# Attention, MLP and token mixing on one core: another order for the head of the kernel (fillers, transposes, epsilon, loads, weight splits)

**Profile.** One profiled execution on the slowest core, in us unless ns is written; L12 is line 12 of the kernel. 1 busy time (PEld: TensorE's weight loads), 2 busy tenths in 40 slices (PEclk: granted clock), 3 DMA queues, 4 the chain that ended last, 5 costly groups with the idle time before them and its releaser, 6 DMA issues.

```text
span 558.7 us, 8824 instructions
## 1 busy us (share of the span) xinstructions
PE 550.2 (98%) x3500; PEld 495.0 (89%) x3500; DVE 252.7 (45%) x629; ACT 162.9 (29%) x423; POOL 184.8 (33%) x167
## 2 busy tenths in 40 slices
PE   9999999999999999999999999999999999999997
PEld 8888788888788888998889998898799999999997
DVE  6666754756546544222222322355865653104034
ACT  4354543542544432111011110345444331000010
POOL 6588000000000000398000510033499796361500
DMA  6725332231211000033200110000032222422102
GB/s 179 241 100 172 95 127 92 91 87 44 87 45 53 12 0 1 1 107 121 75 0 1 56 29 0 1 0 1 1 85 58 56 70 88 127 86 88 54 15 99
DMA packets 24810, 36.96 MB, mean 66 GB/s; under 512 B 2240, under 2 KB 17600, under 8 KB 24768
## 3 DMA queue, kind: packets, MB, share of 16 engines
q1 hardware_dynamic: 24768, 36.38, 21.0%
HBM read 33.23 MB, written 3.15 MB: 65 GB/s over the span
## 4 chain that ended last, share of the span: by engine, by line
PE 95%; DVE 3%; ACT 1%; issue 1%; DVEq 0%; ACTq 0%
PE bank L1406 18%; PE bank L854 12%; PE bank L837 12%; PE bank L1063 12%; PE bank L1081 11%; PE bank L1276 6%; PE bank L1429 6%; PE bank L518 4%; PE bank L488 4%; PE bank L503 3%; PE bank L865 3%; PE bank L1412 1%; PE bank L1285 1%; PE bank L785 1%; PE bank L528 1%
## 5 line engine op out<-in xcount | busy, mean ns | idle before, releaser
L837 PE MATMUL bank<-xnT,w1h 128*128 128x256 f32 x384 | 73.8, 291 | 0.0
L1406 PE MATMUL bank<-ring_h,z_hi 128*128 128x384 f32 x192 | 65.8, 343 | 0.0
L1063 PE MATMUL bank<-xnT,w1h 128*128 128x384 f32 x256 | 65.2, 335 | 0.0
L837 PEld LDWEIGHTS bank<-xnT,w1h 128*128 128x128 f32 x384 | 59.6, 190 | 5.9 <-issue 5.0
L1406 PE MATMUL bank<-ring_h,z_lo 128*128 128x384 f32 x192 | 64.4, 335 | 0.0
L1406 PE MATMUL bank<-ring_l,z_hi 128*128 128x384 f32 x192 | 64.1, 334 | 0.0
L467 ACT ACTIVATE sp_buf<-sp_buf,row_max 128x256 f32<-128x256 f32 (+1 forms) x96 | 46.0, 482 | 38.8 <-DVE row_max L416 38.8
L1192 POOL TENSOR_TENSOR trig<-x,trig 128x512 f32<-128x512 f32 x24 | 32.8, 1386 | 68.3 <-ACT trig L1232 68.3
L776 POOL TENSOR_TENSOR rstd<-rtmp,minus_half 128x2 f32<-128x2 f32 x6 | 4.2, 696 | 154.3 <-DVE rtmp L747 154.3
L837 PE MATMUL bank<-xnT,w1l 128*128 128x256 f32 x192 | 54.1, 282 | 0.0
L1179 POOL TENSOR_TENSOR ring_l<-raw,ring_h 128x768 fp32r<-128x768 f32 x24 | 47.2, 1968 | 2.0
(11 more groups left out here) (115 smaller groups left out, 1139.2 us busy)
## 6 DMA issues: line engine op xcount, KB each, us to landing
raw<-wtokT SPq DMA_DIRECT2D x24, 384.0 KB, 3.2
raw<-w SPq DMA_DIRECT2D x8, 1024.0 KB, 5.4
v_sb<-vwin SPq DMA_DIRECT2D x16, 256.0 KB, 2.6
k_sb<-kcols SPq DMA_DIRECT2D x16, 200.0 KB, 3.2
q_sb<-qT SPq DMA_DIRECT2D x24, 128.0 KB, 2.6
outT<-out_sb SPq DMA_DIRECT2D x16, 192.0 KB, 1.9
v_sb<-vwin SPq DMA_DIRECT2D x8, 192.0 KB, 2.7
k_sb<-kcols SPq DMA_DIRECT2D x8, 136.0 KB, 3.1
```

Of the source, the lines that this page charges most:

```text
L837: last = nc.tensor.matmul(bank_of(n)[:, 0:AN], wt[q][:, d, f * P:(f + 1) * P], xnT[:, AT * c:AT * c + AT, low, d, :], start=(d == 0 and m ...
L1063: last = nc.tensor.matmul(h_bank[f % 2][:, 0:CN], wt[slot][:, d, fs], tokens(low, d), start=first, stop=(d == DC - 1 and wt is w1l))
L1406: last = nc.tensor.matmul(bank, zt[b][:, s, r, ds], wt[j % RING][:, r, :], start=(s == 0 and r == 0 and m == 0), stop=False)
```

**Timings so far.**

- median of 3 runs: 560.72 us (560.48 to 560.81)
- profiled execution, its own time: 560.55 us
- its span, first to last instruction: 558.7 us
- PE busy / weight loads: 98% / 89% of the span
- DVE, ACT, POOL busy: 45%, 29%, 33%
- granted TensorE clock, mean: 1.000
- first MLP product starts: 33.39 us into the span

**Computes.**

```
scores = q k^T / 8 + bias(head, distance)       8 heads of 64; keys: the first n_global = 8 and the last n_local = 96
a      = exp(scores - rowmax);  a = a / (sum(a) + 1e-9)
x      = a v                                     heads side by side
x      = x + relu(layernorm(x) * g @ w_ch1) @ w_ch2          512 -> 2048 -> 512
theta  = x @ w_theta;  zr, zi = x cos(theta), x sin(theta)
u      = x + w_tok_r zr + w_tok_i zi;            out = u + relu(u @ w_ch)
```

**Change tried.**

1. `WARM` gets seven numbers with the sum 32 (8, 2, 1, 2, 3, 2, 14) for eleven with the sum 70.
2. `transpose_probs(k + 1)` and `transpose_back(k)` are issued right behind `attend(k)`, with no filler between; `scores(3)` moves behind `transpose_back(0)`, `scores(4)` from ahead of `attend(3)` to behind `transpose_back(3)`.
3. `den` becomes a ring of four blocks with two numbers for each row sum, the second one preset to 1e-9; `invert_den` adds both with one `tensor_reduce` into a new tile `inv` in place of the `tensor_scalar`.
4. Loads: raw piece 0 goes ahead of `load_v(3)` and `load_qk(4)`, and `load_v(3)` ahead of `load_qk(4)`.
5. Splits of piece 0: ACT makes the high parts of chunks 2 and 3 (`first_highs`, between the last tile copy and `copy_attnT(3)`); POOL makes chunks 0 and 1 whole, `norm_root(0)`, the low part of chunk 2, then waits for both tiles of `xn`, and makes the low part of chunk 3.
6. `xn` is signalled tile by tile; the first transposes of `xn` run tile by tile (`transpose_first_xn`), into four PSUM banks for three.
7. ACT evaluates one exponential of a single column first of all.

```
-WARM = (16, 4, 3, 3, 2, 4, 3, 4, 3, 3, 25)
+WARM = (8, 2, 1, 2, 3, 2, 14)
...
             for c in cs:
+                if j == 0 and c >= 2:
+                    eng.wait_ge(first_high, c - 1)
+                else:
...
+        def first_highs(act):
+            act.wait_ge(raw_loaded[0], 16)
+            for c in range(2, DC):
+                nc.scalar.activation(w1h[0][:, c, :], raw[:, 0, c, :], ACT.Copy).then_inc(first_high, 1)
...
             load_v(2)
+            load_raw(sp, 0)
+            load_v(3)
             load_qk(4)
-            load_raw(sp, 0)
             sp.dma_start(g_col[:, :], g_ln).then_inc(gain_loaded, 16)
-            load_v(3)
...
+            nc.vector.memset(den[:, :, :, :], DEN_EPS).then_inc(fill_ready, 1)
...
-            nc.vector.tensor_scalar(dens, dens, DEN_EPS, None, ALU.add).then_inc(den_step, 1)
+            if k >= DENS:
+                dve.wait_ge(x_written, k - DENS + 1)
+            nc.vector.tensor_reduce(dens, den[:, r:r + AT, :, :], mybir.AxisListType.X,
+                                    ALU.add).then_inc(den_step, 1)
...
-            return turn_bank[n % 3]
+            return banks[2] if n == DC - 1 else turn_bank[n % 3]
...
-            split_raw(pool, 0)
+            split_raw(pool, 0, (0, 1))
             norm_root(pool, 0)
-            pool.wait_ge(norm.xn_ready, 1)
+            split_raw(pool, 0, (2,))
+            pool.wait_ge(norm.xn_ready, AT)
+            split_raw(pool, 0, (3,))
...
+        def transpose_first_xn(pe):
+            for u in range(AT):
+                pe.wait_ge(norm.xn_ready, u + 1)
+                for d in range(DC):
+                    last = nc.tensor.transpose(bank_of(d)[:, u * P:(u + 1) * P], xn[:, u, d * P:(d + 1) * P],
+                                               ident[:, :])
...
             attend(pe, 0)
+            transpose_probs(pe, 1)
+            transpose_back(pe, 0)
             scores(pe, 3)
             keep_busy(WARM[3])
-            transpose_probs(pe, 1)
-            transpose_back(pe, 0)
-            keep_busy(WARM[4])
             attend(pe, 1)
-            keep_busy(WARM[5])
             transpose_probs(pe, 2)
             transpose_back(pe, 1)
-            keep_busy(WARM[6])
+            keep_busy(WARM[4])
             attend(pe, 2)
-            keep_busy(WARM[7])
             transpose_probs(pe, 3)
             transpose_back(pe, 2)
+            attend(pe, 3)
+            keep_busy(WARM[5], banks[5])
+            transpose_back(pe, 3)
             scores(pe, 4)
-            keep_busy(WARM[8])
-            attend(pe, 3)
-            keep_busy(WARM[9], banks[5])
-            transpose_back(pe, 3)
-            keep_busy(WARM[10], banks[5])
-            for d in range(DC):
-                transpose_xn(pe, 0, d)
+            keep_busy(WARM[6], banks[5])
+            transpose_first_xn(pe)
...
             copy_first_probsT(act, 3)
+            first_highs(act)
             copy_attnT(act, 3)
...
+                act.wait_ge(cols_ready, 1)
+                nc.scalar.activation(rstd[:, 0:1], half_pi[:, :], ACT.Exp)
+                act.wait_ge(fill_ready, 2)
                 general_scalar(act)
```

More of the change, by code:

```diff
@@ L46 @@
 SLOTS = 3
+DENS = 4
 DC = DM // P
@@ L114, in program @@
         over = sb("over", [P, 1], I32)[0]
-        den = sb("den", [P, BATCH * UNITS, 2])[0]
+        den = sb("den", [P, DENS * AT, 2, 2])[0]
+        inv = sb("inv", [P, DENS * AT, 2])[0]
         row_max = sb("row_max", [P, BATCH * UNITS, 2])[0]
@@ L185, in program @@
         raw_loaded = [sem(f"raw_loaded{s}") for s in range(2)]
-        raw_high, w_split = sem("raw_high"), sem("w_split")
+        raw_high, first_high, w_split = sem("raw_high"), sem("first_high"), sem("w_split")
         pT_bank = banks[2:4]
@@ L283, in load_raw, with split_raw @@
             eng.dma_start(raw[:, j % 2, :, :], src).then_inc(raw_loaded[j % 2], 16)
-        def split_raw(eng, j):
+        def split_raw(eng, j, cs=range(DC)):
             hi, lo = (w1h, w1l) if j % 2 == 0 else (w2h, w2l)
@@ L289, in split_raw @@
             eng.wait_ge(raw_loaded[j % 2], 16 * (j // 2 + 1))
[L290 to L293, removed]
+            for c in cs:
+                if j == 0 and c >= 2:
+                    eng.wait_ge(first_high, c - 1)
+                else:
+                    eng.tensor_scalar(hi[slot][:, c, :], raw[:, j % 2, c, :], 1.0, 0.0, ALU.mult,
+                                      ALU.add).then_inc(raw_high, 1)
+                    eng.wait_ge(raw_high, j * DC + c + 1 - (2 if j else 0))
                 eng.tensor_tensor(lo[slot][:, c, :], raw[:, j % 2, c, :], hi[slot][:, c, :].bitcast(F32),
                                   ALU.subtract).then_inc(w_split, 1)
+        def first_highs(act):
+            act.wait_ge(raw_loaded[0], 16)
+            for c in range(2, DC):
+                nc.scalar.activation(w1h[0][:, c, :], raw[:, 0, c, :], ACT.Copy).then_inc(first_high, 1)
         def wide(eng):
@@ L433, in invert_den @@
         def invert_den(dve, k):
-            dens = den[:, AT * k:AT * k + AT, :]
+            r = AT * (k % DENS)
+            dens = inv[:, r:r + AT, :]
             dve.wait_ge(probs_ready, 2 * AT * (k + 1))
-            nc.vector.tensor_scalar(dens, dens, DEN_EPS, None, ALU.add).then_inc(den_step, 1)
+            if k >= DENS:
+                dve.wait_ge(x_written, k - DENS + 1)
+            nc.vector.tensor_reduce(dens, den[:, r:r + AT, :, :], mybir.AxisListType.X,
+                                    ALU.add).then_inc(den_step, 1)
             dve.wait_ge(den_step, 2 * k + 1)
@@ L456, in write_x @@
                 o_bank(k)[:, AN:2 * AN].rearrange("p (h d) -> p h d", d=DH),
-                den[:, AT * k:AT * k + AT, :].rearrange("p u h -> p (u h)").unsqueeze(2).broadcast_to([P, 2 * AT, DH]),
+                inv[:, r:r + AT, :].rearrange("p u h -> p (u h)").unsqueeze(2).broadcast_to([P, 2 * AT, DH]),
                 ALU.mult).then_inc(x_written, 1)
@@ L468, in exps @@
                                          bias=row_max[:, AT * k + u, h:h + 1],
-                                         accum_out=den[:, AT * k + u, h:h + 1]).then_inc(probs_ready, 1)
+                                         accum_out=den[:, AT * (k % DENS) + u, h, 0:1]).then_inc(probs_ready, 1)
         def copy_attnT(act, k):
@@ L767, in norm_scale @@
             for u in range(AT):
-                last = nc.vector.tensor_scalar(
+                nc.vector.tensor_scalar(
                     xn[:, u, :].rearrange("p (q d) -> p q d", q=PAIRS), x_tile(c // THIRDS, c % THIRDS * AT + u),
-                    mean_var[:, t0 + u, 0:1], rstd[:, t0 + u:t0 + u + 1], ALU.subtract, ALU.mult)
-            last.then_inc(norm.xn_ready, 1)
+                    mean_var[:, t0 + u, 0:1], rstd[:, t0 + u:t0 + u + 1], ALU.subtract,
+                    ALU.mult).then_inc(norm.xn_ready, 1)
         def norm_root(pool, c):
@@ L780, in transpose_xn @@
             n = turn["xT", c, d]
-            pe.wait_ge(norm.xn_ready, c + 1)
-            if n >= 3:
-                pe.wait_ge(turn_out, n - 2)
+            pe.wait_ge(norm.xn_ready, AT * (c + 1))
+            pe.wait_ge(turn_out, n - 2)
             for u in range(AT):
@@ L786, in transpose_xn @@
             last.then_inc(turn_mm, 1)
+        def transpose_first_xn(pe):
[4 more added lines that the diff above has]
+                                               ident[:, :])
+                    if u == AT - 1:
+                        last.then_inc(turn_mm, 1)
         def xnT_high(act, c, d):
```

**Outcome.** The kernel now needs 1.1% less time.

The changed kernel took 554.16 us (median of 4 runs, 554.08 to 555.60), the kernel before 560.76 us beside it (4 runs, 560.48 to 561.03). The ratio is 0.9888 with a 95% interval of 0.9871 to 0.9906: 6.6 us faster. The forecast was 554.4 us, with a span of 552.4; the profiled execution took 554.20 us with a span of 552.4.

The account below looks back on a forecast made before the run. PE, busy 98% of the span, bounds the kernel. Ring and start 5.8, old fillers 1.3, bank 0.4, less hold 1.25 give 6.3 us: span 552.4, median 554.4 us; 8-in-10 range 552.9 to 558.3.

Parts of the forecast that it names:

- The start: Head: with 8 first fillers PE is free at 3.8 us, so `masks(0)` starts near 6.0, 1.4 us earlier.
- POOL's tables as the next limit: Bias tables, all twelve done at 13.66 us: `masks(3)` can start at 13.7 and no earlier, gain 2.1 us.
- From `masks(3)` to `write_x(3)`: Blocks 2 and 3 of the head, step by step: `write_x(3)` at 20.4 us for 26.21, 5.8 gained including the start.
- the ring: PE, DVE and ACT steps for each block in the head, the real limit behind the fillers; gives 3.7 us after `masks(3)`.
- From `write_x(3)` to `xn`: Statistics, root, Newton steps and scaling: root ready at 22.7 us, `xn` at 24.3 unheld, 25.5 with 1.25 us of hold.
- the hold: DVE's Newton steps or scaling wait for POOL's low part of chunk 2: 1.25 us, between 0 and 1.27.
- From `xn` to the first product: Last stretch, transposes and copies: 0.37 to ACT, 0.59 to DVE, 0.6 to the first MLP product, at 27.1 us.
- One for one: After the first MLP product PE runs almost without gaps, so the head's gain of 6.3 us stays to the end.
- No hold: Rival: DVE's short steps slip in ahead of POOL at the root; 1.25 us comes back, 553.2 us; chance 0.15.
- The waits stay: Rival: fillers covered unseen waits, or v of block 3 lands late; 555.6 to 559.3, at worst 557.2; chance 0.27.
- The clock is lost: Rival: fewer fillers leave matmuls at slow pace, first MLP product at 35.5, 562.8 us; chance 0.09 slower, 0.04 cancelling.
- My price of 0.45: Clock rival: each further microsecond of MLP products at half pace loses 0.45 us; 8 us of these eat the 6.3.

**Why the prediction was right, point by point.**

**The start** was right (5.82 for 6.0), with one step off that had room: the first 16 filler matmuls took 3.71 us, 0.23 each, so PE was free at 4.75, not 3.8. My 0.171 was the mean over two paces, 0.21 us until 4.4 us and 0.11 behind it; the earlier trace rows already had only 20 matmuls in the first 4 us. `scores(0)` was still done (5.61) ahead of DVE's last table (5.90). Part of this is luck: in the execution with the low part moved the slow pace lasted until about 7 us, and `masks(0)` waited for PE until 6.46. The table load is gone from the path; ACT's first exponential starts at 6.26 without it.

**POOL's tables as the next limit** was right (13.76 for 13.7), but I took the PE side of blocks 1 and 2 to have room, and it had almost none. That shows only once the tables are moved (12.98, with `write_x(3)` where it was).

**From `masks(3)` to `write_x(3)`**: 6.84 us for 6.7. `attend(2)` started at 16.16 for 16.1, `attend(3)` at 18.57 for 18.5, `write_x(3)` at 20.60 for 20.4. Every wait in it is one of the ring's own, none of them ACT's new work: its two high parts ran from 18.22 to 19.36, ahead of the end of `attend(3)` at 19.45. I had POOL start its chunks at 14 although my own reckoning had piece 0 land by 15.6; it started at 14.92, behind 1.33 us of waiting for the load, and with the root at 22.15 this cost nothing.

**From `write_x(3)` to `xn`**: the hold is there, and was put too high. From root to `xn` it is 2.69 us for 1.63 before, 1.06 in all where I had put 1.25. Of it 0.85 is the held Newton step, and some 0.2 that DVE was in `masks(4)` when the root came, which the run with the low part moved shows by itself (23.37 to 25.21, 1.84). By the rule of the Trainium skill that the prediction weighed (SBUF — State Buffer, "SBUF: two separate sides") the loser waits to the end of the other's instruction; three pairs of ends here, VectorE's and GpSimd's, agree within 0.03 us (24.13 and 24.11, 23.25 and 23.23, 16.47 and 16.44).

**From `xn` to the first product** is the term that was too small: 2.00 us for 1.6. From `xn` to ACT were 0.48 (25.56 to 26.04) for my 0.37, and DVE's low parts to the product, put at 0.6, took 0.93 (26.63 to 27.56). I had the product wait for one low part. Its bank is one that a transpose filled, so it waits until DVE has read the second one, too: some 0.4 us more, by the spacing of the four (1.66 us in all).

**One for one**: the first product is 5.83 us earlier, the span 6.3. From that product to the end it was 525.3 us before, 524.8 after, and 524.8 (559.7 - 34.85) with the new order and 70 fillers; so about half a microsecond comes with the new order and not with the fillers. 0.26 of it is `scores(5)`: 1.88 us behind the first product before, 1.62 after. The rest is the balance of small steps far behind the head: the products at line 1063 (now 1087) begin at 343.25 and 337.37, 5.9 us apart, and those behind two short steps of DVE in the rotation at 397.92 and 391.72, 6.2 apart. No new gap of PE appeared. This term of zero and the 0.46 by which the first product was late cancel, which is why the span came out so exactly: 6.3 forecast, 6.3 found, with errors of half a microsecond of both signs inside. The mechanism was foreseen; the agreement to a tenth is luck.

**The rivals.** *No hold* is out. *The waits stay* is out: v of block 3 was not late (`attend(3)` waited for DVE's copy, not for a load), and `write_x(3)` came within 0.2 of the forecast. The upper end that I gave it, 559.3, lies above its own worst case, 557.2, and has no reckoning behind it. *The clock is lost* is out as a cause of a slower kernel, but its mechanism exists: without the last fillers PE worked at 0.50 for some 8 us, and the time was 2.6 us longer. My price of 0.45 for each microsecond of products at half pace came from no row; this run gives 0.47 (2.25 us more in the 4.8 from 28.2 to 33). What decided was whether PE worked in the hand-over, not the half-empty first 21 us, as the run with only the last 14 shows; the old order with 32 fillers lost the clock at the same place, behind 2.58 us of idle PE. The granted clock of 1.00 that I took from the earlier trace rows for the first 4 us is no reading: the trace of the kernel before has no record of the clock (last section). One run of the changed kernel had a mean granted clock of 0.997 and took 555.60 us, 1.4 more than the others.

**Which part made the gain?** The fillers: alone they give 5.0 us of 6.6, the rest of the edits alone nothing. But with the count alone 1.6 are missing (2.0 by the two medians themselves; the intervals of the ratios overlap, so the size is rough): 0.9 at full clock, for which the root behind POOL's chunks is the one wait that I saw, and the rest with the granted clock. The epsilon edit gave nothing that can be seen, and edit 5 in its given form cost some 0.4: its hold is shown, the size in the time is rough. The order of the transposes, the loads, the transposes of `xn` by tile and the early exponential were not taken out one by one, so how the rest divides among them is open.

**What to carry to other kernels.**

When filler work is cut, follow each engine's list to the next thing that was late behind it (here a table loop, a POOL queue, a PSUM bank), and expect the gain to end at the nearest; two limits within a tenth of a microsecond have to be moved together. Keep fillers where the engine would wait anyway and drop them where its products are due: here 14 in the hand-over kept the clock at no cost, and of 18 elsewhere no effect was seen. A GpSimd instruction of 1.27 us on SBUF beside a chain of tiny VectorE steps held one of them to its own end (1.01 us for 0.16): put it behind the last of them.

**What the runs showed of the hardware that I had not expected.**

- The hold took a different short VectorE step in each arrangement: `scalar_tensor_tensor` and `tensor_scalar` of two columns took 1.01 and 1.25 us for some 0.16. It does not take every one: `tensor_reduce` of eight columns took 0.15 inside the same kind of GpSimd instruction.
- The first matmuls run at half the later pace in all thirteen traces: fillers of 128 columns 0.21 us apart, then at once 0.11. The change comes at 4.4 us in the kernel before, 4.5 in the changed one and about 7.2 in the execution with the low part moved, where `scores(0)` and `scores(1)` took 2.91 us in all (that the engine was then at its lower level is my inference from the pace). A stretch of the profile without a record of the clock is shown as 1.00. In the changed kernel's trace the records begin at 4.5 us and in the other at 7.2, each just behind the last slow matmul; so the 1.00 of the first row below is not measured. The new kernel has as many matmuls as the old one in its first 4 us, 20 (windows of the kernel after, columns as above):

```profile
1.00:5.00 4.00, 3.96 (x20) 3.81 (x22) 3.00 (x14) 1.21 (x2) 0.95 (x7) 1.00 0.63 153
5.00:9.00 4.00, 3.44 (x32) 2.29 (x29) 2.92 (x19) 2.34 (x10) 3.89 (x7) 1.00 0.89 257
```

- How long this slow start lasts differs from one execution to the next, and the head moves with it: `write_x(3)` was at 20.60 with the change at 4.5 us, at 21.10 and 21.02 with it at 7.2 (low part moved; four fillers behind the transposes). A mean granted clock does not show it.
- The mean granted clock is not the same from run to run of one kernel: 0.993 to 1.000 for the kernel with the old order and 32 fillers, and 3 us between its runs.
